# Both heads' local scores in one group on TensorE, over two banks

## The diff under test

The second head's local scores move to the place of the first head's scores: TensorE does the first head's local and downsampled scores and then the second head's local scores, in one go. The second head's first three bands (`TX` = 3) go to the rest of bank `X`, its last two behind the downsampled scores in bank `Z`, and TensorE waits there for its own downsampled scores. VectorE adds the masks of both heads in a new function `mask_both`, ahead of the first head's maxima; the second head needs two instructions for it, one for each bank. The second head's downsampled scores keep their place and wait for the masks as well.

```diff
@@ -61,6 +61,7 @@
 WQ = WIN - 2 * REACH
 NW = -(-S // WQ)
 TP = NW // 2
+TX = 512 // WIN - TP
 Q0 = [WQ * w if w < NW - 1 else S - WIN for w in range(NW)]
 K0 = [max(q - REACH, 0) if w < NW - 1 else S - WIN for w, q in enumerate(Q0)]
 FIRST = [WQ * w - Q0[w] for w in range(NW)]
@@ -224,7 +225,8 @@
         lag = 1
         qk, vw, vd, prob, probd, qkd, od = (buffers[name][0:1] * PAIRS for name in ("qk", "vw", "vd", "prob", "probd", "qkd", "od"))
         vg = [buffers["vg"][0:1] * 2] * PAIRS
-        sl, sd = [X[:, 0:TP * WIN]] * 2, [Z[0:QT, 0:2 * SD]] * 2
+        sl, sd = [X[:, 0:TP * WIN], X[:, TP * WIN:512]], [Z[0:QT, 0:2 * SD]] * 2
+        rest = Z[:, 2 * SD:2 * SD + (TP - TX) * WIN]
         pt, ptd, pv = X[:, 0:3 * P], Z[0:QT, 0:2 * SD], [X, Z]
         qk_in, vw_in, vg_in = ([sem(f"{name}_in")] * PAIRS for name in ("qk", "vw", "vg"))
 
@@ -236,6 +238,7 @@
     const_in = sem("const_in")
     g_in = sem("g_in")
     masked = sem("masked")
+    masked_part = sem("masked_part")
     setup = sem("setup")
     setup_dve = sem("setup_dve")
     zeroed = sem("zeroed")
@@ -397,13 +400,13 @@
 
 
     PE_STEPS = ("scores0", "local1", "downsampled1", "transposes0", "transposes1", "values")
-    PE_WHERE = (((1, 0), (2, 0), (3, 0), (4, 0), (4, 1), (5, 0)),
-                ((5, 1), (6, 0), (6, 1), (7, 1), (8, 0), (8, 1)),
-                ((9, 0), (9, 1), (10, 0), (11, 1), (12, 0), (12, 1)),
-                ((13, 0), (13, 1), (14, 0), (15, 0), (16, 0), (16, 1)))
-
-
-    PE_WHERE_FIRST = (((1, 0), (2, 0), (3, 0), (4, 1), (5, 0), (5, 1)),) + PE_WHERE[1:]
+    PE_WHERE = (((1, 0), (1, 0), (3, 0), (4, 0), (4, 1), (5, 0)),
+                ((5, 1), (5, 1), (6, 1), (7, 1), (8, 0), (8, 1)),
+                ((9, 0), (9, 0), (10, 0), (11, 1), (12, 0), (12, 1)),
+                ((13, 0), (13, 0), (14, 0), (15, 0), (16, 0), (16, 1)))
+
+
+    PE_WHERE_FIRST = (((1, 0), (1, 0), (3, 0), (4, 1), (5, 0), (5, 1)),) + PE_WHERE[1:]
 
     BESIDE_STEPS = ("down_qk", "less_max0", "exps", "copy_pt0", "copy_pt1", "copy_down")
     BESIDE_WHERE = (((-1, 1), (0, 0), (1, 1), (2, 1), (3, 1), (4, 1)),
@@ -1046,10 +1049,9 @@
             u = 2 * n + s
             sl = kind.sl[s].rearrange("p (t k) -> p t k", k=WIN)
             free = n - kind.lag
-            dve.wait_ge(local_scores, u + 1)
-            if kind is Narrow:
-                dve.wait_ge(pv_done, free + 1)
-                v.tensor_tensor(kind.prob[j][:, s, 0:TP, :], sl, maskb[:, :, :], ALU.add).then_inc(masked, 1)
+            if kind is Wide:
+                dve.wait_ge(local_scores, u + 1)
+            else:
                 dve.wait_ge(masked, u + 1 - 2 * PAIRS)
                 sl = kind.prob[j][:, s, 0:TP, :]
             v.tensor_reduce(lmax[:, s, :], sl, axis=AX.X, op=ALU.max).then_inc(lmax_ready, 1)
@@ -1059,6 +1061,17 @@
 
             v.memset(kind.prob[j][:, s, TP, :], 0.0)
             v.tensor_tensor(kind.prob[j][:, s, 0:TP, :], sl, lmax[:, s, :].unsqueeze(2).to_broadcast([P, TP, WIN]), ALU.subtract).then_inc(diff_ready, 1)
+
+        def mask_both(b, j):
+
+            n = PAIRS * b + j
+            prob = Narrow.prob[j]
+            dve.wait_ge(local_scores, 2 * n + 2)
+            dve.wait_ge(pv_done, n)
+            v.tensor_tensor(prob[:, 0, 0:TP, :], Narrow.sl[0].rearrange("p (t k) -> p t k", k=WIN), maskb[:, :, :], ALU.add).then_inc(masked, 1)
+            v.tensor_tensor(prob[:, 1, 0:TX, :], Narrow.sl[1].rearrange("p (t k) -> p t k", k=WIN), maskb[:, 0:TX, :], ALU.add).then_inc(masked_part, 1)
+            dve.wait_ge(masked_part, n + 1 - PAIRS)
+            v.tensor_tensor(prob[:, 1, TX:TP, :], Narrow.rest.rearrange("p (t k) -> p t k", k=WIN), maskb[:, TX:TP, :], ALU.add).then_inc(masked, 1)
 
         def down_max(kind, b, j, s):
 
@@ -1114,6 +1127,7 @@
                 if what == "down_qk":
                     down_qk(Narrow, c + 1, j)
                 elif what == "less_max0":
+                    mask_both(c + 1, j)
                     less_max(Narrow, c + 1, j, 0)
                 elif what == "exps":
                     less_local_max(Narrow, c + 1, j, 1)
@@ -1368,7 +1382,7 @@
                 if s == 0:
                     pe.wait_ge(x_ready, n)
                 else:
-                    pe.wait_ge(masked, u - 2 * PAIRS)
+                    pe.wait_ge(local_scores, u)
             elif u > 1:
                 pe.wait_ge(diff_ready, u - 1)
                 keep_warm(ps[:, s, :], 1)
@@ -1379,7 +1393,10 @@
                 t_.matmul(sl, identb[:, :], maskb[:, :, :].rearrange("p t k -> p (t k)"), start=True, stop=False, skip_group_check=True)
             for w in range(NW):
                 half, t = w % 2, w // 2
-                ins = t_.matmul(sl[64 * half:64 * half + 64, t * WIN:t * WIN + WIN], q[:, Q0[w]:Q0[w] + WIN], k[:, K0[w]:K0[w] + WIN],
+                if kind is Narrow and s == 1 and w == 2 * TX:
+                    pe.wait_ge(down_scores, u)
+                tile = sl[:, t * WIN:t * WIN + WIN] if kind is Wide or s == 0 or t < TX else kind.rest[:, (t - TX) * WIN:(t - TX) * WIN + WIN]
+                ins = t_.matmul(tile[64 * half:64 * half + 64, :], q[:, Q0[w]:Q0[w] + WIN], k[:, K0[w]:K0[w] + WIN],
                                 start=kind is Narrow, stop=kind is Narrow or w >= NW - 2, skip_group_check=True)
             ins.then_inc(local_scores, 1)
 
@@ -1392,6 +1409,7 @@
             if kind is Narrow:
                 if s == 1:
                     pe.wait_ge(exp_down, u)
+                    pe.wait_ge(masked, u + 1 - 2 * PAIRS)
             elif u > 1:
                 pe.wait_ge(exp_down, u - 1)
             q, k = (kind.qkd[j][64 * s:64 * s + 64, a, :] for a in range(2))
```

## The computation

```python
def sm_attn(qq, kk, vv):
    s = scale * np.matmul(qq, kk.transpose(0, 1, 3, 2))
    s = s - np.max(s, axis=-1, keepdims=True)
    a = np.exp(s)
    a = a / (np.sum(a, axis=-1, keepdims=True) + 1e-09)
    return np.matmul(a, vv)
q_d = q.reshape(B, H, Sd, factor, D).mean(axis=3)      # k_d, v_d alike, factor = 4
out_up = np.repeat(sm_attn(q_d, k_d, v_d), factor, axis=2)
mask = np.abs(pos[:, None] - pos[None, :]) < factor
scores = np.where(mask, scale * np.matmul(q, k.transpose(0, 1, 3, 2)), -1000000000.0)
...
h = x @ w_in                    # x: attention output, 2304 x 512; w_in 512 x 2048
x = (h * np.cos(h)) @ w_out     # then a gated second MLP: rms norm, silu(gate) * val, 512 x 1536
```

## Where the time went without the edit

| | before |
|---|---|
| time, median of 3 runs | 940.59 us (940.12 to 940.88) |
| time of the profiled execution | 944.37 us |
| its span | 942.4 us |
| TensorE matmuls (PE), whole span | 924.0 us, 98% |
| VectorE (DVE) | 672.2 us, 71% |
| ScalarE (ACT) | 459.8 us, 49% |
| GpSimd (POOL) | 341.3 us, 36% |
| 150 to 200 us: PE, DVE, ACT, POOL | 49.11, 39.00, 26.18, 16.80 us |
| 200 to 250 us: PE, DVE, ACT, POOL | 50.00, 34.29, 25.85, 12.67 us |
| shares of the chain that ended last | PE 87%, DVE 4%, ACT 3%, DMA 2% |

### One profiled run, no edit

One profiled execution on the slowest core, in us unless ns is written; L12 is line 12 of the kernel. 1 busy time (PEld: TensorE's weight loads), 2 busy tenths in 40 slices (PEclk: granted clock), 3 DMA queues, 4 the chain that ended last, 5 costly groups with the idle time before them and its releaser, 6 DMA issues.

```text
span 942.4 us, 18178 instructions
## 1 busy us (share of the span) xinstructions
PE 924.0 (98%) x6172; PEld 848.2 (90%) x6176; DVE 672.2 (71%) x1321; ACT 459.8 (49%) x1052; POOL 341.3 (36%) x399
## 2 busy tenths in 40 slices
PE   7888999999999999999999999999999999999998
PEld 4677888888788898898898999999999999999998
DVE  5676876777687777787787846789555888456774
ACT  4576654555455545555555523437333447233353
POOL 5885623322332247658668300360000430002410
PEclk8898999999999999999999999999999999999999
DMA  9641110211121028657766767778887888988883
GB/s 289 240 145 45 66 55 26 86 56 56 37 74 55 24 94 286 229 192 251 267 218 230 259 198 238 243 251 271 271 277 237 248 253 271 293 262 255 252 269 121
DMA packets 90341, 176.49 MB, mean 187 GB/s; under 512 B 9744, under 2 KB 12944, under 8 KB 90256
## 3 DMA queue, kind: packets, MB, share of 16 engines
q1 hardware_dynamic: 90256, 175.38, 57.4%
HBM read 137.59 MB, written 37.75 MB: 186 GB/s over the span
## 4 chain that ended last, share of the span: by engine, by line
PE 87%; DVE 4%; ACT 3%; DMA 2%; POOL 1%; issue 1%; SPq 1%; DVEq 0%; POOLq 0%; ACTq 0%
PE ps L1449 27%; PE ps L1451 26%; PE ps L1450 26%; PE ps L1382 2%; PE ps L1399 2%; PE ps L1442 1%; DMA W_raw<-w 1%; PE ps L1418 1%; PE ps L1434 1%; ACT W L758 1%; PE ps L1421 1%; DMA wsplit<-wp 1%; PE ps L1562 1%; ACT probd L726 1%; DVE ub L1194 0%
## 5 line engine op out<-in xcount | busy, mean ns | idle before, releaser
L1449 PE MATMUL ps<-xo,wu 128*128 128x384 f32 x504 | 169.5, 336 | 0.0
L1451 PE MATMUL ps<-xo,wu 128*128 128x384 f32 x504 | 168.5, 334 | 0.0
L1450 PE MATMUL ps<-xo,wu 128*128 128x384 f32 x504 | 168.5, 334 | 0.0
L1449 PE MATMUL ps<-xs,W 128*128 128x384 f32 x384 | 134.2, 349 | 1.0 <-DVE xs L1092 0.5
L1451 PE MATMUL ps<-xs,W 128*128 128x384 f32 x384 | 130.0, 339 | 0.0
L1450 PE MATMUL ps<-xs,W 128*128 128x384 f32 x384 | 129.6, 338 | 0.0
L671 POOL TENSOR_TENSOR aa<-aa 128x384 f32<-128x384 f32 x18 | 18.3, 1016 | 293.2 <-DVE opd L1292 293.2
L1449 PE MATMUL ps<-W,ring 128*128 128x512 f32 x288 | 116.7, 405 | 0.8 <-DVE ring L1109 0.8
L1451 PE MATMUL ps<-W,ring 128*128 128x512 f32 x288 | 114.1, 396 | 0.0
L1450 PE MATMUL ps<-W,ring 128*128 128x512 f32 x288 | 113.6, 395 | 0.0
L857 ACT ACTIVATE ub<-ub,consts 128x384 f32<-128x384 f32 x96 | 59.1, 616 | 89.5 <-DVE ub L1196 89.3
(11 more groups left out here) (170 smaller groups left out, 1895.5 us busy)
## 6 DMA issues: line engine op xcount, KB each, us to landing
wu<-wsplit SPq DMA_DIRECT2D x378, 256.0 KB, 3.1
wsplit<-wp SPq DMA_DIRECT2D x63, 256.0 KB, 2.6
wsplit<-wpx SPq DMA_DIRECT2D x63, 256.0 KB, 2.6
gv<-wgv SPq DMA_DIRECT2D x18, 512.0 KB, 4.3
W_raw<-w SPq DMA_DIRECT2D x8, 1024.0 KB, 14.6
qk<-qk SPq DMA_DIRECT2D x14, 576.0 KB, 4.2
vw<-vwin SPq DMA_DIRECT2D x14, 384.0 KB, 3.3
vg<-vgrp SPq DMA_DIRECT2D x26, 144.0 KB
```

Source lines behind the costliest of these rows:

```text
L1449: t_.matmul(dst, a_lo, b_hi, start=first, stop=False, skip_group_check=True)
L1450: t_.matmul(dst, a_hi, b_lo, start=False, stop=False, skip_group_check=True)
L1451: return t_.matmul(dst, a_hi, b_hi, start=False, stop=last, skip_group_check=True)
```

## On the chip

Change in run time: +0.82%.

The changed kernel takes 947.04 us (median of 10 runs, 944.35 to 951.23), the kernel before 940.25 us in the runs beside it (936.95 to 942.1): ratio 1.0082, 95% interval 1.0065 to 1.0099. It is slower by 0.8%, 6.1 to 9.3 us by this interval; the two medians alone lie 6.8 us apart.

The account below looks back on a forecast made before the run. TensorE was taken to set the pace. About 4 us lost in pair 0 over three chunks and 1 to 3 us in the nine other pairs were summed as +5 us, giving 945.5 us, range 941.0 to 949.0.

Parts of the forecast that it names:

- taking the second head's scores out of their own slot: TensorE, second head's local scores no longer alone: about 0.2 us back per pair, over 12 pairs 2.4 us.
- the prediction's way to the other side: Both heads' local matmuls run beside the downsampled ones, VectorE hardly delayed: 938.3 us; faster by over 0.2% given 0.14.
- pair 0 would take the whole delay: Second head's downsampled scores, pair 0: TensorE already stood still 0.89 us, so 1.5 us delay lands whole; three chunks, about 4 us.
- pair 1 had 0.75 us of slack against a delay of 1.25: Pair 1, last exponential to TensorE's use of it: 0.75 us slack, delay 1.25, net loss 0.3 to 0.5 us.
- the sum over pairs 1 to 3: Nine pairs other than pair 0: most lose 0.3 to 0.5 us net, less where heads overlap; 1 to 3 us.
- the discount for overlap: Pairs other than pair 0: loss smaller where the two heads overlap, within the 1 to 3 us; no separate size given.

## Afterwards

### Why the prediction was right, and where a term was off

The forecast was 945.5 us, 5 us slower, range 941.0 to 949.0; 947.04 was measured, and the direction, the mechanism and the range held. The size was forecast low, 5 us against 6.8 between the medians.

**Main cause.** The change makes VectorE wait for both heads' local scores and mask both before it turns to the first head's maxima. In pair 1 of chunk 1 these maxima start 3.21 us after the first local scores instead of 2.13; 0.60 of that is the longer wait and 0.48 the added masks. The exponentials behind them end 1.06 us later, and TensorE, which fills nearly all of this stretch, must stand still for them at the second head's downsampled scores: 6.8 us in ten places from 95 us on, against 2.3 us in two. Four runs bear this out. With VectorE alone made late by three more masks ahead of these maxima (1.58 us), TensorE's order left as it was, the old kernel lost 1.31% (1.03 to 1.58), more than the change's 0.82%. With the masks ahead of the maxima cut so that they start 0.39 us earlier, the changed kernel gave back 0.40 to 0.45 us in each pair of chunk 1 and came to 945.22 us. With only the work of the two added masks put into the old kernel (0.46 us, less than the slack), it lost 0.21% (0.05 to 0.37), and pairs 1 to 3 of chunks 1 and 2 not at all. With VectorE as late as in the changed kernel, but pair 2's second downsampled scores on TensorE half a step later, that pair took 22.75 us (three times in one execution) instead of 23.28, less than the 22.94 before the change: TensorE's new group costs nothing by itself.

**That taking the second head's scores out of their own slot would give back 0.2 us a pair** held: 0.19 us in pair 1, from 6.65 to 6.46 us of TensorE, and 0.20 in pair 2 when its standstill was removed. But it does not come 12 times: in pair 0 TensorE stands still anyway, and what the group saves only lengthens the standstill. The 938.3 us of the prediction's way to the other side counted it 12 times (940.6 less 2.4 is 938.2).

**That pair 0 would take the whole delay** held in kind. It had no slack: TensorE already stood 0.89 us there. The 1.5 us of delay were worked out as 1.0 of waiting and 0.55 of masks, though the numbers given for the wait, 156.04 + 0.65 + 0.72 less 156.31, make 1.10; measured were 1.21 and 0.48, in all 1.69. Yet the pair grew by only 1.42 us in chunk 1 and 0.94 in chunk 2, since the later start also moved a subtraction of VectorE clear of GpSimd's work (last section). So the 4 us for three chunks came near (3.5 by the mean of these two) with some luck: the maxima were 1.69 and 1.51 us late, and an effect that was not foreseen took more off than the excess. Chunk 0 does not confirm its third: pair 0 can't be read at one clock there, and the changed kernel doesn't stand for these exponentials in it. About half of chunk 1's growth arrives at a place that was not named: VectorE also does the MLP's own product later, and an up block waits 0.78 us for it.

**That pair 1 had 0.75 us of slack against a delay of 1.25, net 0.3 to 0.5** held: 1.06 us of delay at the end of the exponentials and 0.19 of earlier arrival, less 0.70 of slack (0.75, less the 0.05 that lie between the exponentials' end and the scores even when TensorE stands waiting), is 0.55 of standstill; the trace shows 0.56, 0.37 net. With 0.46 us of masks alone ahead of the maxima this pair did not move (20.83 us): the cost has a threshold.

**The term that was mis-sized** is the sum over pairs 1 to 3, 1 to 3 us "less where heads overlap". Its terms, 4 and 1 to 3, make 5 to 7 us, and the forecast of 5 took the lowest. The pairs took 0.32 to 0.39 us each; nine at 0.35 is 3.2 us. Pairs 2 and 3 have more slack (0.9 to 1.2 us in chunks 1 and 2), but VectorE had been free to start earlier there, so their delay was also larger, 1.52 us. And the two heads' local scores did not overlap with the downsampled ones: the second head's local scores started 0.64 us after the downsampled scores did, as whatever follows those scores does, and held TensorE 0.73 us. So nothing bore out the discount for overlap, or the way to 938.3 us that rested on it. With 3.5 for the three pairs 0 and 3.2 for the others the sum is 6.7 us, 947.0; this takes chunk 0 to be like the two others, while its own stretch, partly at a lower clock, grew by 1.76 us.

The share of VectorE says nothing here: it was busy 71% of the span before and after, and the delay still fell on TensorE, since it lies in the latency from one head's scores to the point where TensorE needs their exponentials.

ScalarE's part of this latency holds a table load, 1.28 us, in every pair; the second head's scores wait behind it. The Trainium skill, "ScalarE: Activation LUTs", section "What ACT_TABLE_LOAD costs", gives about 1283 ns for the load, with which the trace agrees, and a further 1380 ns for a drain: here the load starts 0.02 us after the instruction ahead of it ends and the exponential 0.01 us after the load, so a drain doesn't show.

### What to carry to other kernels

Merging two short pieces on the busiest engine saves its interruptions (0.2 us each here), but whatever the other engines need from the first piece now waits for the second. Before merging, measure the slack: the time from the end of the last instruction of the returning chain to the moment the busy engine takes it up, less the 0.05 us that lay between the two wherever TensorE stood waiting. A delay below it is free (0.46 us cost nothing in pairs 1 to 3 with 0.7 to 1.2 us of slack), what exceeds it is paid in full (0.50 us against 0.32 of slack cost 0.19), and where the engine already stands still the slack is zero. If the merge is wanted, move the consumer of the returning chain later too: half a step for pair 2 turned 0.34 us lost into 0.20 gained.

### What the runs showed of the hardware that was not expected

VectorE's subtraction of the maxima (SBUF operands, 128x320) takes 0.43 us, but up to 1.53 us when a GpSimd instruction is already running as it starts. Timeline of the kernel before, pair 0 of chunk 2:

```profile
247.93 3.04 POOL L635 TENSOR_TENSOR XY<-XY,rinv 128x512 f32 x3 [0.43 <-POOL rinv L631]
250.32 1.00 DVE L1061 TENSOR_TENSOR prob<-prob,lmax 128x320 f32<-128x320 f32 x1
```

The subtraction begins at 250.32 while the GpSimd group runs until 250.97, and ends 0.35 us after it. Of the 24 such subtractions from 50 us on, 11 start while a GpSimd instruction runs, and each ends 0.35 to 0.36 us after that one, 0.43 to 1.53 us long. The other 13 take 0.43 us, also the three that GpSimd joins later. There GpSimd is the one held up, as in pair 2 of chunk 1, where its instruction takes 0.74 us and not the 0.46 of pair 1:

```profile
200.29 0.43 DVE L1061 TENSOR_TENSOR prob<-prob,lmax 128x320 f32<-128x320 f32 x1
200.30 0.74 POOL L577 TENSOR_TENSOR vd<-vg 72x128 f32<-72x128 f32 x1 [0.18 <-POOL vg L572]
```

The Trainium skill, "SBUF — State Buffer", section "SBUF: two separate sides", says that a VectorE instruction with two SBUF inputs and a GpSimd instruction that reads SBUF take a shared pair of ports as an exclusive lock: the one that starts first has it for its whole length, and the other blocks. These rows agree.

This explains why pair 0 differs from chunk to chunk. The later start moved the subtraction past GpSimd's work: it took 0.43 us instead of 1.00 in chunk 2, and 0.46 instead of 0.72 in chunk 1. The maxima's delay plus this difference gives the pair's growth, in the changed kernel and in three others: the old kernel with three more masks ahead of the maxima, the old kernel with only the work of the two added masks, and the changed kernel with fewer masks ahead of them (all in us, against the kernel before):

| kernel, chunk | maxima later | subtraction | sum | distance 0 to 1 |
|---|---|---|---|---|
| changed, 1 | +1.69 | 0.46 - 0.72 = -0.26 | +1.43 | +1.42 |
| changed, 2 | +1.51 | 0.43 - 1.00 = -0.57 | +0.94 | +0.94 |
| three more masks, 1 | +1.57 | 0.56 - 0.72 = -0.16 | +1.41 | +1.42 |
| three more masks, 2 | +1.58 | 0.43 - 1.00 = -0.57 | +1.01 | +1.03 |
| two more masks alone, 1 | +0.46 | 0.95 - 0.72 = +0.23 | +0.69 | +0.69 |
| two more masks alone, 2 | +0.47 | 0.53 - 1.00 = -0.47 | 0.00 | 0.00 |
| fewer masks ahead, 1 | +1.30 | 0.43 - 0.72 = -0.29 | +1.01 | +0.97 |
| fewer masks ahead, 2 | +1.12 | 0.58 - 1.00 = -0.42 | +0.70 | +0.72 |
